# Pooled attention ahead of two MLPs: the attention's products as plain float32 matmuls

## The chip, the cores and the metric

The kernel runs on one core of a Trainium2 chip. The time is the device time in microseconds (us) of one execution. Before the change it is 1802.13 us, the median of three runs (1799.6 to 1802.85).

## The reference

Eight batches of eight heads, 576 tokens and a head size of 64. k and v are first averaged over groups of 8 tokens, so each head attends to 72 positions. Two MLPs follow. All tensors are float32.

```python
pool = 8; Sp = S // pool; scale = 1.0 / np.sqrt(D)
k_p = k.reshape(B, H, Sp, pool, D).mean(axis=3)
v_p = v.reshape(B, H, Sp, pool, D).mean(axis=3)
scores = scale * np.matmul(q, k_p.transpose(0, 1, 3, 2))
scores = scores - np.max(scores, axis=-1, keepdims=True)
attn = np.exp(scores)
attn = attn / (np.sum(attn, axis=-1, keepdims=True) + 1e-09)
x = np.matmul(attn, v_p)                     # -> (B*S, H*D) = 4608 x 512
h = np.maximum(x @ moe_w_in, 0.0)            # 512 -> 2048
x = h * h @ moe_w_out                        # 2048 -> 512
h = x @ moe2_w_in                            # 512 -> 2048
g = np.where(h >= 1, h, np.where(h <= -1, 0.0, (h + 1) ** 2 / 4))
out = g @ moe2_w_out                         # 2048 -> 512
```

## The kernel before

The MLPs work through nine chunks of 512 tokens per layer, 16 blocks of 128 hidden units each (`output` and `hidden`). Every operand of a product is kept as two float32r parts, high and low (`_hi`, `_lo` or index 0 and 1 of `_hl`), and a product is three matmuls: high x high, high x low, low x high. ScalarE rounds out the high part, VectorE subtracts it to get the low part. The attention of a batch is eight units (a pair of heads, half of the tokens); a unit is 9 score matmuls (L696) and 6 value matmuls (L725), with turns through TensorE in between. The first batch's attention runs alone at the start; each later batch's is cut into 27 slots that are put between the MLP's blocks of the chunk before, and each engine goes through the slots in program order. k of two heads stands block-diagonally in `k_bd`, v of each head in a field of 128 columns of which 64 are zero, in `v_pad`.

Of the kernel before, what the change touches and what calls it, by code (L numbers as in the profile page):

```python
# [31 lines left out]
P = 128  # L32
# [26 lines left out]
def attention_two_mlps(nc, q, k, v, w_in, w_out, w_in2, w_out2, out):  # L59
# [29 lines left out]
    with ctx:  # L89
# [16 lines left out]
        q_hl = sb("q_hl", [P, 2, HALF], F32R)  # L106
        probs = sb("probs", [QT, 2, GRP * SP_])
        stat = sb("stat", [QT, 2, 4, GRP])
        pT_hl = sb("pT_hl", [SP_, 2, 2, HALF], F32R)
# [3 lines left out]
        v_sum = sb("v_sum", [SP_, 2, D])  # L113

        k_bd = sb("k_bd", [P, 2, 2 * SP_], F32R)
        v_pad = sb("v_pad", [SP_, 2, 2 * P], F32R)
# [76 lines left out]
        q_hi_done = sem("q_hi_done")  # L193
        q_split = sem("q_split")
        k_hi_done = sem("k_hi_done")
        k_split = sem("k_split")
        v_hi_done = sem("v_hi_done")
        v_split = sem("v_split")
# [9 lines left out]
        p_hi_done = sem("p_hi_done")  # L208
        p_split = sem("p_split")
# [17 lines left out]
        def v_heads(hl):  # L227

            return v_pad[:, hl, :].rearrange("n (x d) -> n x d", d=D)[:, 0:4:3, :]
# [157 lines left out]
        @block.gpsimd  # L387
        def _(pool):
            nc.gpsimd.memset(ident[:], 0.0).then_inc(zeroed, 1)
            nc.gpsimd.memset(half_bias[:], 0.5).then_inc(zeroed, 1)  # L390
            nc.gpsimd.memset(k_bd[:].bitcast(F32), 0.0).then_inc(zeroed, 1)
            nc.gpsimd.memset(v_pad[:].bitcast(F32), 0.0).then_inc(zeroed, 1)
            pool.wait_ge(zeroed, 4)
            nc.gpsimd.affine_select(out=ident[:], in_=ident[:], compare_op=ALU.not_equal, fill=1.0, base=0,
                                    pattern=[[-1, P]], channel_multiplier=1).then_inc(consts_ready, 1)

            def pool_sum(b, n):

                which, hp = KV_ORDER[n]
                raw = kv_raw[:, n % 2]  # L400
                pool.wait_ge(kv_loaded[n % 2], b.times(DMA * KD, DMA * (n // 2 + 1)))
                for i, width in enumerate((POOL * D // 2, POOL * D // 4)):
                    nc.gpsimd.tensor_tensor(raw[:, :, 0:width], raw[:, :, 0:width],  # L403
                                            raw[:, :, width:2 * width], ALU.add).then_inc(kv_add, 1)
                    pool.wait_ge(kv_add, b.times(4 * KD, 2 * n + i + 1))
                if hp or not first_batch(b):

                    pool.wait_ge((k_turned, v_split)[which], b.times(KD, hp))
                nc.gpsimd.tensor_tensor((k_sum, v_sum)[which][:], raw[:, :, 0:D], raw[:, :, D:2 * D],
                                        ALU.add).then_inc(kv_pooled, 1)  # L410

            def attention_slot(b, s):
                u, r = divmod(s, 3)
                if s in KV_POOL_SLOT:
                    pool_sum(b, KV_POOL_SLOT.index(s))
                if r == 2 and u < NU:

                    pool.wait_ge(recip_done, b.times(NU, u + 1))
                    nc.gpsimd.tensor_tensor(groups(probs[:, u % 2, :]), groups(probs[:, u % 2, :]),  # L419
                                            row_stat(u % 2, 3), ALU.mult).then_inc(probs_ready, 1)  # L420

            for s in range(SLOTS):
                attention_slot(At(0), s)
            for s in range(SLOTS):
                attention_slot(At(1), s)
            with pool.Fori(0, (NC - 3) // 2) as i:
                for side in range(2):
                    for s in range(SLOTS):
                        attention_slot(At(2 + side, i, 2), s)
# [3 lines left out]
        def _(act):  # L433
# [8 lines left out]
            def attention_slot(b, s):  # L442
                u, r = divmod(s, 3)
                w = q_unit(b, s)
                if w is not None:
                    act.wait_ge(q_turned, b.times(NU, w + 1))
                    nc.scalar.copy(q_hl[:, 0, :], q_bank(b, w)[:, 0:HALF]).then_inc(q_hi_done, 1)  # L447
                if w is not None and w % 2 == 0:
                    if first_batch(b) and w == 0:
                        act.wait_ge(consts_ready, 1)  # L450
                    for a in range(2):
                        nc.scalar.mul(k_bd[a * D:(a + 1) * D, 0, a * SP_:(a + 1) * SP_],
                                      k_columns(b, w // 2)[a * D:(a + 1) * D, :],
                                      SCORE_SCALE).then_inc(k_hi_done, 1)
                if r == 1 and u < NU:
                    act.wait_ge(shifted, b.times(NU, u + 1))
                    nc.scalar.activation(probs[:, u % 2, :], probs[:, u % 2, :], ACT.Exp).then_inc(exp_done, 1)
# [6 lines left out]
                if (r == 2 and 1 <= u < NU) or s == SLOTS - 2:  # L464
                    w = u - 1
                    act.wait_ge(probs_turned, b.times(NU, w + 1))
                    nc.scalar.copy(pT_hl[:, 0, :, :], prob_banks(b)[0:SP_, :, 0:HALF]).then_inc(p_hi_done, 1)
                if r == 2 and u % 2 == 1:
                    act.wait_ge(kv_pooled, kv_count(b, 1, u // 2))
                    nc.scalar.mul(v_heads(0), v_sum[:], 1.0 / POOL).then_inc(v_hi_done, 1)  # L470
# [71 lines left out]
        def _(dve):  # L542
# [5 lines left out]
            def attention_slot(b, s):  # L548
# [9 lines left out]
                w = q_unit(b, s)  # L558
                if w is not None:
                    dve.wait_ge(q_hi_done, b.times(NU, w + 1))  # L560
                    if w % 2 == 0:
                        dve.wait_ge(k_hi_done, b.times(2 * KD, w + 2))
                    nc.vector.tensor_tensor(q_hl[:, 1, :], q_bank(b, w)[:, 0:HALF], q_hl[:, 0, :].bitcast(F32),  # L563
                                            ALU.subtract).then_inc(q_split, 1)
                if w is not None and w % 2 == 0:
                    for a in range(2):
                        block_at = slice(a * D, (a + 1) * D), slice(a * SP_, (a + 1) * SP_)
                        low = nc.vector.scalar_tensor_tensor(  # L568
                            out=k_bd[block_at[0], 1, block_at[1]], in0=k_columns(b, w // 2)[block_at[0], :],
                            scalar=SCORE_SCALE, in1=k_bd[block_at[0], 0, block_at[1]].bitcast(F32),  # L570
                            op0=ALU.mult, op1=ALU.subtract)
                    low.then_inc(k_split, 1)
# [5 lines left out]
                if (r == 2 and 1 <= u < NU) or s == SLOTS - 2:  # L578
                    w = u - 1
                    dve.wait_ge(p_hi_done, b.times(NU, w + 1))  # L580
                    nc.vector.tensor_tensor(pT_hl[:, 1, :, :], prob_banks(b)[0:SP_, :, 0:HALF],
                                            pT_hl[:, 0, :, :].bitcast(F32), ALU.subtract).then_inc(p_split, 1)
                if r == 2 and u % 2 == 1:
                    dve.wait_ge(v_hi_done, b.times(KD, u // 2 + 1))
                    nc.vector.scalar_tensor_tensor(
                        out=v_heads(1), in0=v_sum[:], scalar=1.0 / POOL,
                        in1=v_heads(0).bitcast(F32), op0=ALU.mult, op1=ALU.subtract).then_inc(v_split, 1)
                if r == 2 and u < NU:
# [4 lines left out]
                    nc.vector.tensor_scalar(stat[:, u % 2, 2, :], stat[:, u % 2, 1, :], EPS, None,  # L593
                                            ALU.add).then_inc(eps_done, 1)
# [83 lines left out]
        def _(pe):  # L678
            def attention_slot(b, s):
# [4 lines left out]
                if r == 1 and u < NU:  # L684

                    pe.wait_ge(q_split, b.times(NU, u + 1))
                    pe.wait_ge(k_split, b.times(KD, u // 2 + 1))
# [6 lines left out]
                    for j in range(NJ):  # L694
                        for n, (left, right) in enumerate(((0, 0), (0, 1), (1, 0))):
                            mm = nc.tensor.matmul(score_bank(b, u)[0:QT, j * 2 * SP_:(j + 1) * 2 * SP_],  # L696
                                                  q_hl[:, left, j * QT:(j + 1) * QT],
                                                  k_bd[:, right, :], start=(n == 0), stop=(n == 2))
                    mm.then_inc(scores_ready, 1)
                w = q_unit(b, s)  # L700
                if w is not None:

                    if later:
                        pe.wait_ge(p_split, b.times(NU, max(w - 1, 0)))
# [12 lines left out]
                if w is not None:  # L717

                    pe.wait_ge(p_split, b.times(NU, w + 1))
                    pe.wait_ge(v_split, b.times(KD, w // 2 + 1))  # L720
                    if w >= 2 and not later:
                        pe.wait_ge(x_split, b.times(NU, w - 1))
                    for a in range(2):
                        for n, (left, right) in enumerate(((0, 0), (0, 1), (1, 0))):
                            mm = nc.tensor.matmul(pv_bank(b, w)[:, 0:HALF],  # L725
                                                  v_pad[:, left, a * P:(a + 1) * P],
                                                  pT_hl[:, right, a, :], start=(a == 0 and n == 0),
                                                  stop=(a == 1 and n == 2))
                    mm.then_inc(pv_ready, 1)
                if (r == 2 and 1 <= u < NU) or s == SLOTS - 2:  # L730
# [8 lines left out]
                    elif w:  # L739
                        pe.wait_ge(p_split, b.times(NU, w))  # L740
# [105 lines left out]
```

## Time and profile before

| | before |
|---|---|
| time, median of 3 | 1802.13 us |
| span of the profiled execution | 1799.2 us |
| PE (TensorE matmul) busy | 1759.1 us, 98% |
| PEld (weight load) busy | 1456.6 us, 81% |
| DVE (VectorE) busy | 856.9 us, 48% |
| ACT (ScalarE) busy | 559.0 us, 31% |
| POOL (GpSimd) busy | 249.6 us, 14% |
| PE busy from 0 to 55 us | 40.31 us |
| PE busy from 200 to 800 us | 588.68 us (196.42 + 196.13 + 196.13) |
| chain that ended last, by engine | PE 88%, DVE 6%, ACT 3%, issue 2%, POOL 1%, DMA 1% |
| granted TensorE clock, all 40 slices | 9 (in tenths of full speed, 9 is 90% or more) |

The profiled execution took 1799.6 us beside its span of 1799.2 us. PE is the matmul part of TensorE; matmuls are pipelined, so a single one's length (its mean of some 390 ns) is longer than the time from one to the next. The spacing of starts in the timeline tells what a matmul occupies. The chain that ended last follows the work back from the last instruction to what released each step.

### The profile page before, as it was taken

To read this page: it belongs to the slowest core of one execution; us is meant where nothing else is said; L and a number is where in the kernel's file an instruction comes from. 1 tells how busy PE (TensorE), PEld (TensorE's weight loads), DVE (VectorE), ACT (ScalarE), POOL (GpSimd) and SP (SyncE) were. 2 spreads that over 40 slices of the span, in tenths; PEclk is the share of its full clock that TensorE was granted. 3 is DMA by queue.
4 is the path that set the end of the run, shared out by engine and by line. 5 is a ranking of instruction groups with operands and counts; after the bars stand their busy time and mean duration, and the time that the engine had idled before them with its cause. 6 is when DMAs were issued, how large, how long until landed. Compare 5 with 4: busy or idle time off the path is not lost.

```text
span 1799.2 us, 22925 instructions
## 1 busy us (share of the span) xinstructions
PE 1759.1 (98%) x8480; PEld 1456.6 (81%) x8480; DVE 856.9 (48%) x1432; ACT 559.0 (31%) x997; POOL 249.6 (14%) x265
## 2 busy tenths in 40 slices
PE   7799999999999999999999999999999999999999
PEld 6688888887888888888888788888888888888887
DVE  6675554545555464553234534343434343434343
ACT  3344333333333333333224422222222222222222
POOL 6242323313233131320000000000000000000000
PEclk9999999999999999999999999999999999999999
DMA  6453323233142422423024402020102010101000
GB/s 182 125 153 121 106 67 116 86 112 87 54 128 73 128 71 62 123 76 130 1 94 138 143 1 71 0 70 0 70 0 70 0 70 0 70 0 70 0 24 24
DMA packets 122441, 131.10 MB, mean 73 GB/s; under 512 B 44032, under 2 KB 76800, under 8 KB 122368
## 3 DMA queue, kind: packets, MB, share of 16 engines
q1 hardware_dynamic: 122368, 130.05, 23.1%
q8 instruction: 55, 0.90, 0.2%
q14 instruction: 18, 0.15, 0.0%
HBM read 82.84 MB, written 47.19 MB: 72 GB/s over the span
## 4 chain that ended last, share of the span: by engine, by line
PE 88%; DVE 6%; ACT 3%; issue 2%; POOL 1%; DMA 1%; DVEq 0%; POOLq 0%; ACTq 0%; SPq 0%
PE ps_h L758 43%; PE ps_y L780 39%; PE ps_a L696 2%; PE ps_a L725 2%; PE ps_a L743 2%; ACT act_f L475 1%; DVE g_hl L605 1%; DVE sq_f L601 1%; DVE q_hl L563 1%; DVE w_lo L545 1%; DVE xo_hl L576 1%; ACT g_hl L477 1%; PE ps_a L712 1%; DVE k_bd L568 0%; ACT q_hl L447 0%
## 5 line engine op out<-in xcount | busy, mean ns | idle before, releaser
L758 PE MATMUL ps_h<-xc,w_hi 128*128 128x512 f32 x2304 | 717.1, 392 | 2.5 <-DMA xc<-attn_out_hl 2.5
L758 PEld LDWEIGHTS ps_h<-xc,w_hi 128*128 128x128 f32 x2304 | 426.6, 188 | 87.2 <-issue 2.8
L758 PE MATMUL ps_h<-xc,w_lo 128*128 128x512 f32 x1152 | 449.7, 390 | 0.0
L780 PE MATMUL ps_y<-w_hi,g_hl 128*128 128x512 f32 x1152 | 378.3, 389 | 3.1 <-DVE stage L625 2.2
L780 PE MATMUL ps_y<-g_hl,w_hi 128*128 128x512 f32 x1152 | 361.5, 395 | 2.5 <-DVE g_hl L605 2.5
L601 DVE TENSOR_TENSOR sq_f<-act_f 128x512 f32<-128x512 f32 x144 | 102.9, 715 | 330.4 <-ACT act_f L475 330.4
L780 PEld LDWEIGHTS ps_y<-w_hi,g_hl 128*128 128x128 f32 x1152 | 216.3, 188 | 48.7 <-DVE stage L625 2.6
L758 PEld LDWEIGHTS ps_h<-xc,w_lo 128*128 128x128 f32 x1152 | 216.3, 188 | 46.2
L482 ACT ACTIVATE act_f<-act_f,half_bias 128x512 f32<-128x512 f32 x144 | 104.3, 724 | 478.1 <-DVE act_f L612 478.1
L780 PEld LDWEIGHTS ps_y<-g_hl,w_hi 128*128 128x128 f32 x1152 | 211.0, 189 | 42.9 <-DVE g_hl L605 3.2
L780 PE MATMUL ps_y<-g_hl,w_lo 128*128 128x512 f32 x576 | 225.3, 391 | 0.0
L780 PE MATMUL ps_y<-w_lo,g_hl 128*128 128x512 f32 x576 | 224.1, 389 | 0.0
L612 DVE TENSOR_SCALAR act_f<-ps_h 128x512 f32<-128x512 f32 x144 | 99.5, 691 | 249.9 <-PE ps_h L758 249.9
L475 ACT ACTIVATE act_f<-ps_h 128x512 f32<-128x512 f32 x144 | 86.1, 598 | 361.4 <-PE ps_h L758 361.4
L403 POOL TENSOR_TENSOR kv_raw<-kv_raw 72x512 f32<-72x512 f32 (+1 forms) x128 | 155.3, 1213 | 122.3 <-DMA kv_raw<-in_k 117.3
L615 DVE TENSOR_TENSOR act_f<-ps_h,act_f 128x512 f32<-128x512 f32 x144 | 99.7, 693 | 113.9 <-ACT act_f L482 113.9
L618 DVE TENSOR_TENSOR g_hl<-act_f,g_hl 128x512 fp32r<-128x512 f32 x144 | 99.8, 693 | 98.9 <-ACT g_hl L485 98.9
L605 DVE TENSOR_TENSOR g_hl<-sq_f,g_hl 128x512 fp32r<-128x512 f32 x144 | 126.3, 877 | 6.3 <-DVE sq_f L601 0.4
L780 PEld LDWEIGHTS ps_y<-g_hl,w_lo 128*128 128x128 f32 x576 | 108.5, 188 | 23.6
L780 PEld LDWEIGHTS ps_y<-w_lo,g_hl 128*128 128x128 f32 x576 | 108.1, 188 | 22.4
L485 ACT CAST g_hl<-act_f 128x512 fp32r<-128x512 f32 x144 | 89.4, 621 | 109.3 <-DVE act_f L615 109.3
L419 POOL TENSOR_TENSOR probs<-probs,stat 96x432 f32<-96x432 f32 x64 | 62.2, 971 | 415.7 <-DVE stat L596 415.7
(60 smaller groups left out, 1084.2 us busy)
## 6 DMA issues: line engine op xcount, KB each, us to landing
attn_out_hl<-xo_hl SPq DMA_DIRECT2D x64, 288.0 KB, 2.3
xc<-attn_out_hl SPq DMA_DIRECT2D x36, 512.0 KB, 3.7
mlp_out_hl<-stage SPq DMA_DIRECT2D x36, 512.0 KB, 4.3
xc<-mlp_out_hl SPq DMA_DIRECT2D x36, 512.0 KB, 5.8
kv_raw<-in_k SPq DMA_DIRECT2D x32, 288.0 KB
q_raw<-in_q SPq DMA_DIRECT2D x128, 72.0 KB, 2.1
kv_raw<-in_v SPq DMA_DIRECT2D x32, 288.0 KB
out<-stage SPq DMA_DIRECT2D x36, 256.0 KB, 2.1
```

The source lines that it names most:

```text
L403: nc.gpsimd.tensor_tensor(raw[:, :, 0:width], raw[:, :, 0:width], raw[:, :, width:2 * width], ALU.add).then_inc(kv_add, 1)
L419: nc.gpsimd.tensor_tensor(groups(probs[:, u % 2, :]), groups(probs[:, u % 2, :]), row_stat(u % 2, 3), ALU.mult).then_inc(probs_ready, 1)
L475: nc.scalar.activation(act_f[:, f % 2, :], ps_h[:, f % 2, :], ACT.Relu).then_inc(relu_done, 1)
L482: nc.scalar.activation(act_f[:, f % 2, :], act_f[:, f % 2, :], ACT.Square, bias=half_bias[:, 0:1], scale=0.5).then_inc(ramp_done, 1)
L485: nc.scalar.copy(g_hl[:, f % 2, 0, :], act_f[:, f % 2, :]).then_inc(g_hi_done, 1)
L601: nc.vector.tensor_tensor(sq_f[:, f % 2, :], act_f[:, f % 2, :], act_f[:, f % 2, :], ALU.mult).then_inc(square_done, 1)
L605: nc.vector.tensor_tensor(g_hl[:, f % 2, 1, :], sq_f[:, f % 2, :], g_hl[:, f % 2, 0, :].bitcast(F32), ALU.subtract).then_inc(g_ready, 1)
L612: nc.vector.tensor_scalar(act_f[:, f % 2, :], ps_h[:, f % 2, :], 1.0, -1.0, ALU.min, ALU.max).then_inc(clip_done, 1)
L615: nc.vector.tensor_tensor(act_f[:, f % 2, :], ps_h[:, f % 2, :], act_f[:, f % 2, :], ALU.max).then_inc(bend_done, 1)
L618: nc.vector.tensor_tensor(g_hl[:, f % 2, 1, :], act_f[:, f % 2, :], g_hl[:, f % 2, 0, :].bitcast(F32), ALU.subtract).then_inc(g_ready, 1)
L758: mm = nc.tensor.matmul(ps_h[:, f % 2, :], left[:, f, kd * P:(kd + 1) * P], xc[:, buf, right, kd, :], start=(kd == 0 and n == 0), stop=(kd ...
L780: mm = nc.tensor.matmul(ps_y[:, m, :], left, right, start=(f == 0 and n == 0), stop=(f == NF - 1 and n == 2))
```

## The change

The score and value products take plain float32 operands, and one matmul stands where three stood: 3 score matmuls and 2 value matmuls a unit. The low parts of q, k, the turned probabilities and v are no longer made, on VectorE, nor the high part of v, on ScalarE. The score scale moves into the exponential's `scale`, the pooling's division into the reciprocal's argument. GpSimd writes the pooled v straight into `v_pad`, whose two slots now alternate by pair of heads. The attention output is still split in two (`xo_hl`).

```diff
-        q_hl = sb("q_hl", [P, 2, HALF], F32R)
+        q_t = sb("q_t", [P, HALF])
-        pT_hl = sb("pT_hl", [SP_, 2, 2, HALF], F32R)
+        p_t = sb("p_t", [SP_, 2, HALF])
-        v_sum = sb("v_sum", [SP_, 2, D])
-
-        k_bd = sb("k_bd", [P, 2, 2 * SP_], F32R)
-        v_pad = sb("v_pad", [SP_, 2, 2 * P], F32R)
+        v_pad = sb("v_pad", [SP_, 2, 2 * P])
+
+        k_bd = sb("k_bd", [P, 2 * SP_])
...
         # gpsimd
-                if hp or not first_batch(b):
-
-                    pool.wait_ge((k_turned, v_split)[which], b.times(KD, hp))
-                nc.gpsimd.tensor_tensor((k_sum, v_sum)[which][:], raw[:, :, 0:D], raw[:, :, D:2 * D],
-                                        ALU.add).then_inc(kv_pooled, 1)
+                if which == 0 and (hp or not first_batch(b)):
+                    pool.wait_ge(k_turned, b.times(KD, hp))
+                if which == 1 and (hp >= 2 or not first_batch(b)):
+                    pool.wait_ge(pv_ready, b.times(NU, 2 * (hp - 1)))
+                nc.gpsimd.tensor_tensor(k_sum[:] if which == 0 else v_heads(hp % 2), raw[:, :, 0:D],
+                                        raw[:, :, D:2 * D], ALU.add).then_inc(kv_pooled, 1)
...
         # scalar
-                    nc.scalar.copy(q_hl[:, 0, :], q_bank(b, w)[:, 0:HALF]).then_inc(q_hi_done, 1)
+                    nc.scalar.copy(q_t[:], q_bank(b, w)[:, 0:HALF]).then_inc(q_copied, 1)
...
-                    nc.scalar.activation(probs[:, u % 2, :], probs[:, u % 2, :], ACT.Exp).then_inc(exp_done, 1)
+                    nc.scalar.activation(probs[:, u % 2, :], probs[:, u % 2, :], ACT.Exp,
+                                         scale=SCORE_SCALE).then_inc(exp_done, 1)
...
-                    nc.scalar.copy(pT_hl[:, 0, :, :], prob_banks(b)[0:SP_, :, 0:HALF]).then_inc(p_hi_done, 1)
-                if r == 2 and u % 2 == 1:
-                    act.wait_ge(kv_pooled, kv_count(b, 1, u // 2))
-                    nc.scalar.mul(v_heads(0), v_sum[:], 1.0 / POOL).then_inc(v_hi_done, 1)
+                    nc.scalar.copy(p_t[:], prob_banks(b)[0:SP_, :, 0:HALF]).then_inc(p_copied, 1)
...
         # vector
-                w = q_unit(b, s)
-                if w is not None:
-                    dve.wait_ge(q_hi_done, b.times(NU, w + 1))
-                    if w % 2 == 0:
-                        dve.wait_ge(k_hi_done, b.times(2 * KD, w + 2))
-                    nc.vector.tensor_tensor(q_hl[:, 1, :], q_bank(b, w)[:, 0:HALF], q_hl[:, 0, :].bitcast(F32),
-                                            ALU.subtract).then_inc(q_split, 1)
-                if w is not None and w % 2 == 0:
-                    for a in range(2):
-                        block_at = slice(a * D, (a + 1) * D), slice(a * SP_, (a + 1) * SP_)
-                        low = nc.vector.scalar_tensor_tensor(
-                            out=k_bd[block_at[0], 1, block_at[1]], in0=k_columns(b, w // 2)[block_at[0], :],
-                            scalar=SCORE_SCALE, in1=k_bd[block_at[0], 0, block_at[1]].bitcast(F32),
-                            op0=ALU.mult, op1=ALU.subtract)
-                    low.then_inc(k_split, 1)
...
-                if (r == 2 and 1 <= u < NU) or s == SLOTS - 2:
-                    w = u - 1
-                    dve.wait_ge(p_hi_done, b.times(NU, w + 1))
-                    nc.vector.tensor_tensor(pT_hl[:, 1, :, :], prob_banks(b)[0:SP_, :, 0:HALF],
-                                            pT_hl[:, 0, :, :].bitcast(F32), ALU.subtract).then_inc(p_split, 1)
-                if r == 2 and u % 2 == 1:
-                    dve.wait_ge(v_hi_done, b.times(KD, u // 2 + 1))
-                    nc.vector.scalar_tensor_tensor(
-                        out=v_heads(1), in0=v_sum[:], scalar=1.0 / POOL,
-                        in1=v_heads(0).bitcast(F32), op0=ALU.mult, op1=ALU.subtract).then_inc(v_split, 1)
...
         # tensor
                     for j in range(NJ):
-                        for n, (left, right) in enumerate(((0, 0), (0, 1), (1, 0))):
-                            mm = nc.tensor.matmul(score_bank(b, u)[0:QT, j * 2 * SP_:(j + 1) * 2 * SP_],
-                                                  q_hl[:, left, j * QT:(j + 1) * QT],
-                                                  k_bd[:, right, :], start=(n == 0), stop=(n == 2))
+                        mm = nc.tensor.matmul(score_bank(b, u)[0:QT, j * 2 * SP_:(j + 1) * 2 * SP_],
+                                              q_t[:, j * QT:(j + 1) * QT], k_bd[:], start=True, stop=True)
...
                     for a in range(2):
-                        for n, (left, right) in enumerate(((0, 0), (0, 1), (1, 0))):
-                            mm = nc.tensor.matmul(pv_bank(b, w)[:, 0:HALF],
-                                                  v_pad[:, left, a * P:(a + 1) * P],
-                                                  pT_hl[:, right, a, :], start=(a == 0 and n == 0),
-                                                  stop=(a == 1 and n == 2))
+                        mm = nc.tensor.matmul(pv_bank(b, w)[:, 0:HALF], v_pad[:, (w // 2) % 2, a * P:(a + 1) * P],
+                                              p_t[:, a, :], start=(a == 0), stop=(a == 1))
```

## Rows read from the trace of the kernel before

**Rows 1.** Timeline of PE, mid-kernel: start us, length us, engine, line, operation.
```profile
515.46 0.91 PE L696 MATMUL ps_a<-k_bd,q_hl 128*96 128x144 f32 x9
516.21 0.67 PE L780 MATMUL ps_y<-g_hl,w_hi 128*128 128x512 f32 x2
...
529.56 1.04 PE L725 MATMUL ps_a<-pT_hl,v_pad 72*128 72x288 f32 x6
530.43 0.63 PE L780 MATMUL ps_y<-g_hl,w_hi 128*128 128x512 f32 x2
```

**Rows 2.** Waits of PE, 55 to 800 us: total us, times, longest us.
```profile
PE ps_a L696 <- DVE xo_hl L576: 10.6, 21, 0.6
```

**Rows 3.** Chain that ended last, 0 to 55 us: start us, us, what.
```profile
16.11 0.47 DVE q_hl L563
...
22.39 0.75 DVE pT_hl L581
...
24.15 0.91 POOL probs L419
```

More of the change, by code:

```diff
@@ L192, in attention_two_mlps @@
         k_turned = sem("k_turned")
[L193 to L198, printed above, removed]
+        q_copied = sem("q_copied")
+        k_copied = sem("k_copied")
         scores_ready = sem("scores_ready")
@@ L207, in attention_two_mlps @@
         probs_turned = sem("probs_turned")
-        p_hi_done = sem("p_hi_done")
-        p_split = sem("p_split")
+        p_copied = sem("p_copied")
         pv_ready = sem("pv_ready")
@@ L225, in row_stat, with v_heads @@
             return stat[:, par, i, :].unsqueeze(2).to_broadcast([QT, GRP, SP_])
-        def v_heads(hl):
-            return v_pad[:, hl, :].rearrange("n (x d) -> n x d", d=D)[:, 0:4:3, :]
+        def v_heads(slot):
+            return v_pad[:, slot, :].rearrange("n (x d) -> n x d", d=D)[:, 0:4:3, :]
         def chunk_slots(f, side):
@@ L390, in _ @@
             nc.gpsimd.memset(half_bias[:], 0.5).then_inc(zeroed, 1)
-            nc.gpsimd.memset(k_bd[:].bitcast(F32), 0.0).then_inc(zeroed, 1)
-            nc.gpsimd.memset(v_pad[:].bitcast(F32), 0.0).then_inc(zeroed, 1)
+            nc.gpsimd.memset(k_bd[:], 0.0).then_inc(zeroed, 1)
+            nc.gpsimd.memset(v_pad[:], 0.0).then_inc(zeroed, 1)
             pool.wait_ge(zeroed, 4)
@@ L451, in attention_slot @@
                     for a in range(2):
-                        nc.scalar.mul(k_bd[a * D:(a + 1) * D, 0, a * SP_:(a + 1) * SP_],
-                                      k_columns(b, w // 2)[a * D:(a + 1) * D, :],
-                                      SCORE_SCALE).then_inc(k_hi_done, 1)
+                        nc.scalar.copy(k_bd[a * D:(a + 1) * D, a * SP_:(a + 1) * SP_],
+                                       k_columns(b, w // 2)[a * D:(a + 1) * D, :]).then_inc(k_copied, 1)
                 if r == 1 and u < NU:
                     act.wait_ge(shifted, b.times(NU, u + 1))
-                    nc.scalar.activation(probs[:, u % 2, :], probs[:, u % 2, :], ACT.Exp).then_inc(exp_done, 1)
+                    nc.scalar.activation(probs[:, u % 2, :], probs[:, u % 2, :], ACT.Exp,
+                                         scale=SCORE_SCALE).then_inc(exp_done, 1)
                 w = pv_unit(b, s)
@@ L592, in attention_slot @@
                     dve.wait_ge(sum_done, b.times(NU, u + 1))
-                    nc.vector.tensor_scalar(stat[:, u % 2, 2, :], stat[:, u % 2, 1, :], EPS, None,
-                                            ALU.add).then_inc(eps_done, 1)
+                    nc.vector.tensor_scalar(stat[:, u % 2, 2, :], stat[:, u % 2, 1, :], EPS, float(POOL),
+                                            ALU.add, ALU.mult).then_inc(eps_done, 1)
                     dve.wait_ge(eps_done, b.times(NU, u + 1))
@@ L684, in attention_slot @@
                 if r == 1 and u < NU:
-                    pe.wait_ge(q_split, b.times(NU, u + 1))
-                    pe.wait_ge(k_split, b.times(KD, u // 2 + 1))
+                    pe.wait_ge(q_copied, b.times(NU, u + 1))
+                    pe.wait_ge(k_copied, b.times(2 * KD, 2 * (u // 2 + 1)))
                     if u >= 2 and later:
@@ L703, in attention_slot @@
                     if later:
-                        pe.wait_ge(p_split, b.times(NU, max(w - 1, 0)))
+                        pe.wait_ge(p_copied, b.times(NU, max(w - 1, 0)))
                     if w % 2 == 0:
@@ L717, in attention_slot @@
                 if w is not None:
-                    pe.wait_ge(p_split, b.times(NU, w + 1))
-                    pe.wait_ge(v_split, b.times(KD, w // 2 + 1))
+                    pe.wait_ge(p_copied, b.times(NU, w + 1))
+                    pe.wait_ge(kv_pooled, kv_count(b, 1, w // 2))
                     if w >= 2 and not later:
@@ L739, in attention_slot @@
                     elif w:
-                        pe.wait_ge(p_split, b.times(NU, w))
+                        pe.wait_ge(p_copied, b.times(NU, w))
                     for a in range(2):
```

## The prediction

> TensorE bounds the kernel: it is busy 98% of the span and has the chain of waits almost to itself. Outside the first 55 us, what the attention costs is therefore mostly the TensorE time of its products, inserted between the MLP's.
>
> There are 64 units (8 batches of 8), 56 of them behind the start. In the middle of the kernel a unit's nine score products take 516.21 - 515.46 = 0.75 us, 83 ns each for 144 columns, and its six value products 0.87 us, 145 ns each for 288 columns [rows 1]. The granted clock is 1.0 there, that is 2.4 GHz, so the columns alone would be 60 and 120 ns.
>
> The change issues three and two instead. No row shows what such a product costs. My estimate: a float32 product made of two halves on each side, with none left out, is four passes where the kernel now runs three. At the spacing of the rows that is 12 x 83 = 1.00 us and 8 x 145 = 1.16 us, 0.54 us more in a unit, 30 us over 56. If the passes inside one instruction follow one another without gaps, it is 12 x 60 = 0.72 and 8 x 120 = 0.96 us, 0.06 us more, 3 us in all. I take 22 us.
>
> The Trainium skill ("FP8 and Floating Point Precision", TensorE Precision Notes) says that true FP32 takes four passes through the array. No run here shows that yet.
>
> Against it: VectorE loses q's and k's second halves ahead of the attention output's, and TensorE waited 10.6 us for that output [rows 2]. I take back 7 us. In the start the chain goes through VectorE's second half of the turned probabilities, 0.75 us, in five of the units, and through that of q, 0.47 us [rows 3]. GpSimd's 0.91 us and its pooling stay on the chain [rows 3], so I take 4 us.
>
> Sum: 1802 + 22 - 7 - 4 = 1813 us.
>
> The strongest way to end faster: gapless passes cost only the 3 us while both savings are had in full, 1802 + 3 - 8 - 5 = 1792 us. On the other side weight loads that a float32 product doesn't hide would add to all five products.
>
> I predict 1813 us, 1793 to 1842. Chances: faster 0.22, the same 0.12, slower 0.66.

## The result and the profile after

The kernel after takes 1792.30 us (median of four runs, 1791.74 to 1793.95), where the kernel before took 1800.87 us in the same comparison. The ratio is 0.9953 (95% interval 0.9939 to 0.9967): 8.6 us faster, a gain of half a per cent. The two profiled executions, from which everything below is read, lie 7.0 us apart in their spans.

| | before | after |
|---|---|---|
| span of the profiled execution | 1799.2 us | 1792.2 us |
| PE busy | 1759.1 us | 1758.9 us |
| DVE busy | 856.9 us | 760.9 us |
| ACT busy | 559.0 us | 551.2 us |
| POOL busy | 249.6 us | 236.1 us |
| chain that ended last: PE, DVE | 88%, 6% | 95%, 2% |
| granted clock, 20 to 40 us and 40 to 55 us | 1.00, 1.00 | 0.83, 0.69 |

TensorE is busy for the same time in a shorter span. VectorE lost 96 us of work, and its share of the chain fell from 6% to 2%. First the products. The timeline of PE in the middle of the kernel after answers to [rows 1] (start us, length us, engine, line, operation):

```profile
509.01 0.90 PE L662 MATMUL ps_a<-k_bd,q_t 128*96 128x144 f32 x6
509.65 0.72 PE L742 MATMUL ps_y<-g_hl,w_hi 128*128 128x512 f32 x2
510.21 0.40 PE L742 MATMUL ps_y<-g_hl,w_lo 128*128 128x512 f32 x1
...
523.18 0.41 PE L677 MATMUL ps_a<-ident,q_raw 96*128 96x96 f32 x3
523.43 1.16 PE L689 MATMUL ps_a<-p_t,v_pad 72*128 72x288 f32 x4
524.21 0.84 PE L742 MATMUL ps_y<-g_hl,w_hi 128*128 128x512 f32 x2
524.89 0.39 PE L742 MATMUL ps_y<-g_hl,w_lo 128*128 128x512 f32 x1
```

A plain float32 product has two records: 6 for three products, 4 for two. The starts behind such a group are shifted into the group that follows (`x2` takes 0.56 and 0.68 us to the next start, 0.46 us is usual), so the fair measure goes to the third matmul behind it, less the usual 0.46 us. The lines of before that are needed for the same measure:

```profile
516.72 0.39 PE L780 MATMUL ps_y<-g_hl,w_lo 128*128 128x512 f32 x1
...
529.37 0.41 PE L712 MATMUL ps_a<-ident,q_raw 96*128 96x96 f32 x3
...
530.90 0.40 PE L780 MATMUL ps_y<-g_hl,w_lo 128*128 128x512 f32 x1
```

Scores: 516.72 - 515.46 - 0.46 = 0.80 us before, 510.21 - 509.01 - 0.46 = 0.74 us after. Turn of q and values together, taken as one since the turn's matmuls run into the values' first: 530.90 - 529.37 - 0.46 = 1.07 us before, 524.89 - 523.18 - 0.46 = 1.25 us after. A unit's products cost 0.12 us more, 7 us in 56 units. Over the 53 or 54 units between 80 and 800 us where this can be read, the medians are 0.80 and 0.745 us for the scores and 0.89 and 1.01 us for the values alone, so the place is typical. The time came from elsewhere. PE's waits from 55 to 800 us after, which answer to [rows 2] (engine, tile, line, what it waited for, total us, times, longest us):

```profile
PE ps_a L705 <- DVE probs L548: 5.0, 7, 1.4
PE ps_y L742 <- DVE g_hl L572: 2.4, 1, 2.4
PE ps_h L720 <- DMA xc<-attn_out_hl: 1.3, 1, 1.3
```

The 21 waits ahead of the scores are gone. One of them in the timeline of before:

```profile
532.98 0.39 PE L780 MATMUL ps_y<-g_hl,w_lo 128*128 128x512 f32 x1
533.91 0.28 PE L696 MATMUL ps_a<-k_bd,q_hl 128*96 128x144 f32 x1 [0.54 <-DVE xo_hl L576]
```

From start to start it is 0.93 us where 0.23 is usual: 0.70 us lost. The view of the waits counts 0.54, since it begins at the modelled end of a pipelined matmul. By the starts, 15 of the 21 lose 0.70 us, three 0.74 and three 0.39, so waits that the view sums to 10.6 us cost 13.9 us.

The beginning of the chain that ended last, and the places where the MLP's first value rows start and the eighth chunk's output is taken, first of before and then of after:

```profile
65.78 4.68 PE ps_y L780 x12
...
836.75 2.48 DVE L625 TENSOR_TENSOR stage<-ps_y,stage 128x512 fp32r<-128x512 f32 x4
```

```profile
62.80 4.58 PE ps_y L742 x12
...
828.18 2.48 DVE L592 TENSOR_TENSOR stage<-ps_y,stage 128x512 fp32r<-128x512 f32 x4
```

The start is 3.0 us shorter in these two executions. The stretch that holds the seven later batches' attention, from the first mark to the second, is 771.0 us before and 765.4 us after: 5.6 us. Behind it TensorE does the same work in both, but the rest of the span is 962.4 us before and 964.0 us after, 1.6 us longer. Both have a wait of TensorE of 2.17 us for VectorE's `stage` there. Behind it the granted clock stays at 1.00 before (starts some 0.23 us apart), while after it is 0.83 from 1005 to 1015 us, and TensorE's matmuls start 0.43 us apart:

```profile
1008.56 1.05 PE L742 MATMUL ps_y<-w_hi,g_hl 128*128 128x512 f32 x2
1009.41 0.63 PE L742 MATMUL ps_y<-w_lo,g_hl 128*128 128x512 f32 x1
```

So 3.0 + 5.6 - 1.6 is the 7.0 us between the spans.

The chain of the start, after, against [rows 3] (start us, us, what):

```profile
20.90 0.91 POOL probs L414
21.81 1.24 POOL kv_raw L397
...
25.87 7.31 DMA attn_out_hl<-xo_hl
...
35.20 4.88 DMA kv_raw<-in_v
```

VectorE's 0.75 us steps are out of it, and transfers are in: a store of the attention output takes 7.31 us to land. TensorE is busy for 13.69 us from 20 to 40 us, where it was busy for 19.55 before, and its granted clock is lower there and up to 55 us (the table's last line). So part of the start's matmuls run at the lower level, 1.2 GHz, where none did before; what that costs was not measured apart.

### The profile page after: what moved, and what is told of

It is laid out like the page before. It is cut to its first block, busy times and chain, and to the rows that moved or that the text cites. A ratio compares the mean times of both kernels' runs of the same rounds, so it can differ in the third digit from the quotient of the medians.

```text
span 1792.2 us, 21966 instructions
## 1 busy us (share of the span) xinstructions
PE 1758.9 (98%) x8160; PEld 1446.2 (81%) x8160; DVE 760.9 (42%) x1208; ACT 551.2 (31%) x965; POOL 236.1 (13%) x265
## 4 chain that ended last, share of the span: by engine, by line
PE 95%; DVE 2%; DMA 1%; ACT 1%; POOL 1%; issue 0%; SPq 0%; ACTq 0%; POOLq 0%
PE ps_h L720 44%; PE ps_y L742 43%; PE ps_a L689 3%; PE ps_a L662 2%; PE ps_a L705 2%; PE ps_a L677 1%; DVE sq_f L568 1%; DMA attn_out_hl<-xo_hl 1%; POOL kv_raw L397 0%; DVE probs L548 0%; DMA kv_raw<-in_v 0%; ACT act_f L467 0%; DVE stat L546 0%; DVE w_lo L537 0%; DMA xc<-attn_out_hl 0%
## 5 line engine op out<-in xcount | busy, mean ns | idle before, releaser
L742 PE MATMUL ps_y<-g_hl,w_hi 128*128 128x512 f32 x1152 | 371.1, 403 | 2.5 <-DVE g_hl L572 2.4
L568 DVE TENSOR_TENSOR sq_f<-act_f 128x512 f32<-128x512 f32 x144 | 112.3, 780 | 419.4 <-ACT act_f L467 419.4
L397 POOL TENSOR_TENSOR kv_raw<-kv_raw 72x512 f32<-72x512 f32 (+1 forms) x128 | 135.7, 1060 | 137.0 <-DMA kv_raw<-in_k 129.9
L572 DVE TENSOR_TENSOR g_hl<-sq_f,g_hl 128x512 fp32r<-128x512 f32 x144 | 109.2, 758 | 5.8
```

The lines of the kernel that those rows point to most:

```text
L568: nc.vector.tensor_tensor(sq_f[:, f % 2, :], act_f[:, f % 2, :], act_f[:, f % 2, :], ALU.mult).then_inc(square_done, 1)
L572: nc.vector.tensor_tensor(g_hl[:, f % 2, 1, :], sq_f[:, f % 2, :], g_hl[:, f % 2, 0, :].bitcast(F32), ALU.subtract).then_inc(g_ready, 1)
L742: mm = nc.tensor.matmul(ps_y[:, m, :], left, right, start=(f == 0 and n == 0), stop=(f == NF - 1 and n == 2))
```

## Why the waits ahead of the scores went: the first look

The score matmuls wait for the attention output's low part, which VectorE makes, behind whatever stands ahead of it there. VectorE in the timeline of before, then GpSimd:

```profile
527.37 0.75 DVE L581 TENSOR_TENSOR pT_hl<-ps_a,pT_hl 72x576 fp32r<-72x576 f32 x1 [1.51 <-ACT pT_hl L467]
528.04 0.28 DVE L585 SCALAR_TENSOR_TENSOR v_pad<-v_sum,v_pad 72x128 fp32r<-72x128 f32 x1
...
530.86 1.66 DVE L605 TENSOR_TENSOR g_hl<-sq_f,g_hl 128x512 fp32r<-128x512 f32 x1
532.45 0.45 DVE L563 TENSOR_TENSOR q_hl<-ps_a,q_hl 128x288 fp32r<-128x288 f32 x1
532.81 0.46 DVE L568 SCALAR_TENSOR_TENSOR k_bd<-ps_a,k_bd 64x72 fp32r<-64x72 f32 x2
533.31 0.46 DVE L576 TENSOR_TENSOR xo_hl<-ps_a,xo_hl 128x288 fp32r<-128x288 f32 x1
...
530.20 2.92 POOL L403 TENSOR_TENSOR kv_raw<-kv_raw 72x512 f32<-72x512 f32 x2
```

The same place after:

```profile
523.94 0.98 DVE L568 TENSOR_TENSOR sq_f<-act_f 128x512 f32<-128x512 f32 x1 [2.61 <-ACT act_f L467]
524.96 0.83 DVE L572 TENSOR_TENSOR g_hl<-sq_f,g_hl 128x512 fp32r<-128x512 f32 x1
525.71 0.45 DVE L553 TENSOR_TENSOR xo_hl<-ps_a,xo_hl 128x288 fp32r<-128x288 f32 x1
...
522.28 2.10 POOL L397 TENSOR_TENSOR kv_raw<-kv_raw 72x512 f32<-72x512 f32 x2
```

Two things differ. The low parts of q and k (0.86 us up to the output's subtraction) are gone. And `g_hl` takes 0.83 us, not 1.66: before, GpSimd's two pooling adds run beside it, and they are lengthened too, 2.92 for 2.10 us. After, they start earlier: the low parts of the probabilities and of v (some 0.9 us of VectorE, which waits for ScalarE's high part before them) no longer stand ahead of the sum and the reciprocal that GpSimd's normalising waits for. From the end of the exponential to the start of the normalising it is 2.9 us before and 1.1 us after. The overlap is not gone altogether, since `sq_f` now takes 0.98 us where 0.69 is usual; the two operations together take 1.81 us, not 2.35. Which of the two took the waits away is what the first experiments ask.

## Experiments

### Each half of the change alone

Scores plain, values split (`q_hl`, `k_bd` as after; `pT_hl`, `v_pad`, `v_sum` as before):

```diff
+                        mm = nc.tensor.matmul(score_bank(b, u)[0:QT, j * 2 * SP_:(j + 1) * 2 * SP_],
+                                              q_t[:, j * QT:(j + 1) * QT], k_bd[:], start=True, stop=True)
...
                         for n, (left, right) in enumerate(((0, 0), (0, 1), (1, 0))):
                             mm = nc.tensor.matmul(pv_bank(b, w)[:, 0:HALF],
                                                   v_pad[:, left, a * P:(a + 1) * P],
```

> Only the scores change: three plain float32 matmuls, no low parts of q and k; the values keep their six float32r matmuls and the low parts of p and v. Theory (the time came from TensorE's waits for VectorE's queue, in which the low parts of q and k stood ahead of the attention output's; the plain value products cost time): products 56 x (0.75 - 0.80) = -3 us, waits ahead of the scores -15 us, start -1 us: 1801 - 19 = 1782 us, faster than the full change at 1792. Rival A (the plain products themselves are what is cheaper, waits don't matter): only the 3 us of the scores, 1797 us. Rival B (the waits went because GpSimd's adds slid away from VectorE's g_hl subtraction, not because of the low parts): 1797 us as well, with the waits ahead of the scores still there.

Measured: 1784.29 us, ratio 0.9908 (0.9891 to 0.9924), 2 us over the theory's number. The waits ahead of the scores are gone from its trace.

Values plain, scores split, the other half:

```diff
                         for n, (left, right) in enumerate(((0, 0), (0, 1), (1, 0))):
                             mm = nc.tensor.matmul(score_bank(b, u)[0:QT, j * 2 * SP_:(j + 1) * 2 * SP_],
                                                   q_hl[:, left, j * QT:(j + 1) * QT],
...
+                        mm = nc.tensor.matmul(pv_bank(b, w)[:, 0:HALF], v_pad[:, (w // 2) % 2, a * P:(a + 1) * P],
+                                              p_t[:, a, :], start=(a == 0), stop=(a == 1))
```

> Only the values change: two plain float32 matmuls, GpSimd writes v into the padded tile, no low parts of p and v; the scores keep nine float32r matmuls and the low parts of q and k. Theory: products 56 x 0.17 = +9 us, the waits ahead of the scores stay (0.7 us in 21 units), the start gives 2 us: 1801 + 7 = 1808 us, slower than before. Rival A: faster than before, 1797 us or less. Rival B: the waits ahead of the scores are gone, since GpSimd's work is what this half moves: 1801 + 9 - 15 - 2 = 1793 us.

Measured: 1796.94 us, ratio 0.9973 (0.9962 to 0.9983). That is rival A's time, and of rival B it has the missing waits; it is not the theory's 1808. PE's waits:

```profile
PE ps_a L680 <- DVE xo_hl L570: 2.0, 3, 0.7
```

Three are left of 21, with the low parts of q and k in place. VectorE and GpSimd at the same spot:

```profile
530.23 0.84 DVE L589 TENSOR_TENSOR g_hl<-sq_f,g_hl 128x512 fp32r<-128x512 f32 x1
...
527.57 2.08 POOL L399 TENSOR_TENSOR kv_raw<-kv_raw 72x512 f32<-72x512 f32 x2
```

The collision with `g_hl` is gone at this place, and that was enough. The expectation's mistake was to hold one cause for the only one.

### VectorE's low parts of q and k, without and with the plain products

The kernel before without them:

```diff
-                    nc.vector.tensor_tensor(q_hl[:, 1, :], q_bank(b, w)[:, 0:HALF], q_hl[:, 0, :].bitcast(F32),
-                                            ALU.subtract).then_inc(q_split, 1)
...
-                                                  q_hl[:, left, j * QT:(j + 1) * QT],
-                                                  k_bd[:, right, :], start=(n == 0), stop=(n == 2))
+                                                  q_hl[:, 0, j * QT:(j + 1) * QT],
+                                                  k_bd[:, 0, :], start=(n == 0), stop=(n == 2))
```

> The kernel before without VectorE's low parts of q and k; the nine float32r score matmuls all stay, and read the high parts in place of the low ones (so the low x high terms are left out). TensorE's work is that of before. Theory: the waits ahead of the scores go, -15 us, start -1 us: 1785 us. Rival A: 1801 us. Rival B: 1799 to 1801 us, waits still there.

Measured: 1787.48 us, ratio 0.9923 (0.9907 to 0.9940). The waits ahead of the scores are gone (the largest wait of PE in the stretch is now that of the turned probabilities):

```profile
PE ps_a L728 <- DVE probs L556: 4.8, 7, 1.4
```

So taking away this cause alone is enough too.

The kernel after with them:

```diff
+        q_low = sb("q_low", [P, HALF], F32R)
+        k_low = sb("k_low", [P, 2 * SP_], F32R)
...
+                    nc.vector.tensor_tensor(q_low[:], q_bank(b, w)[:, 0:HALF], q_t[:],
+                                            ALU.subtract).then_inc(q_split, 1)
...
-                    pe.wait_ge(q_copied, b.times(NU, u + 1))
+                    pe.wait_ge(q_split, b.times(NU, u + 1))
```

> The kernel after, and VectorE still makes the low parts of q and k into tiles that nobody reads; the scores wait for them as before. TensorE's work is that of after. Theory: the waits ahead of the scores come back, 10 to 15 us: 1802 to 1807 us. Rivals A and B: 1792 to 1794 us.

Measured: 1797.11 us, ratio 0.9976 (0.9966 to 0.9985), 5 us over the kernel after. Between the two expectations: only three waits come back.

```profile
PE ps_a L681 <- DVE xo_hl L572: 2.1, 3, 0.7
```

The three waits are less than the 5 us. Its profiled execution is 2.9 us longer than that of the kernel after, and its first value row comes 1.5 us later, at 64.32 us. The rest is open.

### The collision with GpSimd, by itself

```diff
-                for i, width in enumerate((POOL * D // 2, POOL * D // 4)):
+                for i, width in enumerate((32, 16)):
```

> The kernel before, but GpSimd's two wide pooling adds (72x512 and 72x256 outputs) are cut to 72x64 and 72x32, so part of the averaging is left out. VectorE's and TensorE's work is that of before, low parts and all. Theory, as it stands now: the waits ahead of the scores have two causes that need each other, the queue of low parts on VectorE and the collision of GpSimd's adds with VectorE's g_hl subtraction (1.66 us where 0.69 is usual); taking either away removes them. So here the g_hl subtraction is back at 0.7 us, and 18 or more of the 21 waits ahead of the scores are gone, 12 to 15 us, and the start is shorter by up to 8 us as GpSimd's adds were on its chain: 1778 to 1789 us. Rival (the queue of low parts alone makes the waits, whatever GpSimd does): waits as before, only the start shorter, 1793 us or more.

Measured: 1779.68 us, ratio 0.9872 (0.9852 to 0.9892).

```profile
PE ps_a L696 <- DVE xo_hl L576: 0.8, 3, 0.3
```

`g_hl` takes 0.69 us at all four places between 505 and 535 us. The low parts of q and k still stand ahead of the output's, and the waits are down to 0.8 us. The wait of 0.70 us was the end of a sum, 0.86 us of q and k plus 0.97 us of collision; taking either away leaves nothing of it. With shorter adds GpSimd's own queue is shorter too, so this run alone doesn't tell the collision from an earlier GpSimd; the queue of VectorE in the trace of before, where `g_hl` stands directly ahead of q's low part, does. The gain is also more than the waits ahead of the scores: those ahead of the turns of the probabilities, 2.1 us before, are gone from its view, and the first value row comes 2.5 us earlier.

### What a plain product costs

```diff
-                    for a in range(2):
+                    for a in (0, 1, 0, 1):
                         mm = nc.tensor.matmul(pv_bank(b, w)[:, 0:HALF], v_pad[:, (w // 2) % 2, a * P:(a + 1) * P],
```

> The kernel after, with the pair of value matmuls issued twice in a row (the second pair overwrites the first, so the result is the same). It prices a plain float32 product of 288 columns on the path. Four gapless passes: 56 x 8 x 120 ns = 54 us behind the start, and 0 to 15 us in it, where the clock is partly at half: 1846 to 1861 us. Four passes with the gaps of the float32r ones (145 ns each): 65 us, 1857 to 1875 us. Cheaper than four passes (three): 40 us, 1833 to 1845 us.

Measured: 1847.77 us, ratio 1.0250 (1.0229 to 1.0271); its span is 1843.5 us, 51.3 us over that of the kernel after, and its stretch of the seven later batches 817.2 us, 51.8 us over it.

```profile
506.91 2.10 PE L689 MATMUL ps_a<-p_t,v_pad 72*128 72x288 f32 x8
...
509.31 0.39 PE L742 MATMUL ps_y<-g_hl,w_lo 128*128 128x512 f32 x1
```

That is a little under the 54 us of four gapless passes, and far from the other two. Four products take 509.31 - 506.91 - 0.46 = 1.94 us, 0.485 each. 288 columns at 2.4 GHz are 0.12 us, so that is four passes with hardly a gap.

### Weights of 64 columns

```diff
-                        mm = nc.tensor.matmul(pv_bank(b, w)[:, 0:HALF], v_pad[:, (w // 2) % 2, a * P:(a + 1) * P],
-                                              p_t[:, a, :], start=(a == 0), stop=(a == 1))
+                        mm = nc.tensor.matmul(pv_bank(b, w)[a * D:(a + 1) * D, 0:HALF],
+                                              v_pad[:, (w // 2) % 2, a * (P + D):a * (P + D) + D],
+                                              p_t[:, a, :], start=True, stop=True)
```

> The kernel after, but the weights of a value matmul are the 64 columns of v of its own head, and each of the two matmuls writes its own 64 partitions; the zero columns aren't loaded or multiplied. If a plain float32 matmul costs its four passes over the 288 moving columns whatever the number of weight columns: 1791 to 1793 us, the same as after. If the two heads' matmuls run side by side, since they use different columns of the array: up to 56 x 0.48 = 27 us less, 1765 us.

Measured: 1785.89 us, ratio 0.9904 (0.9887 to 0.9920). 6 us less than after, neither the same nor the 27.

```profile
520.13 0.41 PE L677 MATMUL ps_a<-ident,q_raw 96*128 96x96 f32 x3
520.48 0.71 PE L689 MATMUL ps_a<-p_t,v_pad 72*64 72x288 f32 x4
...
521.69 0.40 PE L743 MATMUL ps_y<-g_hl,w_lo 128*128 128x512 f32 x1
```

Turn and values take 521.69 - 520.13 - 0.46 = 1.10 us, not 1.25. The Trainium skill ("TensorEngine Tiling (Array Packing)", Tiling Modes) says that different tiles of the array can load weights and multiply in parallel. Here 0.15 us of some 0.96 were saved; two heads side by side throughout would have saved 0.48. So if the two ran side by side, then only in part; which passes did is not shown. The weight loads have 64 columns too, not 128, and the two causes were not told apart.

### The start

Five kernels, all meant for the first 60 us: weight loads later, the last attention slot ahead of the weight splits, both on the kernel with plain scores alone, and values plain in the first batch only (once as it is, once with both edits).

```diff
-                if 4 <= s < 12 and s % 2 == 0:
-                    load_w((s - 4) // 2, w_in, w_out, (s - 4) // 2)
+                if 12 <= s < 20 and s % 2 == 0:
+                    load_w((s - 12) // 2, w_in, w_out, (s - 12) // 2)
```

> The kernel after, with the first layer's first four weight loads (1 MB in all at each half of the start) issued by the loading queue from slot 12 to 18 of the first batch instead of 4 to 10. It asks where the rest of the start's gain went. Theory: VectorE's and ScalarE's saved work made the start wait for transfers instead: a store of the attention output took 7.3 us to land beside the weight loads and held the loading queue; with the weights later it lands in some 2 to 3 us, and the first value row of the MLP comes 2 to 5 us earlier than its 62.8 us: 1787 to 1790 us. Rival (GpSimd's additions and TensorE set the start, the store's landing hides behind them): 1791 to 1793 us.

Measured: 1792.01 us, ratio 0.9945 (0.9929 to 0.9962), the same as after. Its first value row comes at 65.03 us, not earlier but 2.2 us later than after. The chain goes through later stores instead:

```profile
36.27 6.46 DMA attn_out_hl<-xo_hl
...
44.27 5.07 DMA attn_out_hl<-xo_hl
```

```diff
-            for s in range(SLOTS - 1):
+            for s in range(SLOTS):
                 attention_slot(At(0), s)
             split_w(0)
             split_w(1)
-            attention_slot(At(0), SLOTS - 1)
             split_w(2)
```

> The kernel after, with the first batch's last attention slot ahead of the splits of the first two weight blocks on ScalarE and VectorE, not behind them. In the trace of after the last output's low part waits for ScalarE's w_hi (1.05 us) and two of VectorE's w_lo (2.36 us); its store and the load of x (2.2 and 4.2 us) come after that, time in which the splits can run. The start should be shorter by 3 us: 1789 us. If the splits then end last instead: 1791 to 1792 us.

Measured: 1793.18 us, ratio 0.9953 (0.9936 to 0.9969), the same. The splits end last instead, and TensorE then has 21 matmuls to run before the first hidden block is done. They take 0.31 us each, where 0.23 is usual at the full clock: the granted clock of this kernel is 0.50 from 40 to 55 us and 0.79 from 55 to 70.

```profile
53.62 1.24 DVE w_lo L536
...
54.90 6.51 PE ps_h L718 x21
```

Both edits on the kernel with plain scores and split values:

> Plain scores and split values (1784 us), with both edits of the start: weight loads from slot 12 on, last attention slot ahead of the splits. If the start's chain with split values goes through VectorE and GpSimd more than through the transfers, only the second edit tells: 1781 us. If both tell: 1778 us.

Measured: 1786.73 us, ratio 0.9916 (0.9899 to 0.9932): nothing gained over 1784.29. The first value row comes at 67.63 us, where it was 65.24.

Values plain in the first batch, split in the seven later ones:

```diff
+                        if not later:
+                            mm = nc.tensor.matmul(pv_bank(b, w)[:, 0:HALF],
+                                                  v_0[:, (w // 2) % 2, a * P:(a + 1) * P],
+                                                  p_0[:, a, :], start=(a == 0), stop=(a == 1))
+                            continue
```

> Plain float32 scores in all batches; values plain in the first batch (the start) and as three float32r passes, with low parts of p and v on VectorE, in the seven later ones. Theory: the time with plain scores and split values (1784) less what the plain values gave in the start (first value row of the MLP at 62.8 us after the full change, 65.2 us with split values): 1782 us. Rival (with plain values in the start GpSimd and the transfers set its length, and the rest is given back in the first chunk): 1784 us.

Measured: 1786.66 us, ratio 0.9909 (0.9893 to 0.9926). Its MLP starts as late as with split values:

```profile
65.22 5.49 PE ps_y L784 x12
```

The same with both edits of the start:

> Plain scores, values plain in the first batch and split in the later ones (1786.7 us), with both edits of the start. Theory: plain values in the start gained nothing before since the transfers ended the waits; with the transfers out of the way they do: 1777 us, 1 to 3 us under the kernel with split values in the start. Rival: the same as that kernel, within 1 us, or slower, since batch 1 is disturbed.

Measured: 1785.02 us, ratio 0.9907 (0.9891 to 0.9924), not the 1777 of the theory, though its first value row comes at 62.97 us. The five kernels between 1784.3 and 1786.7 us can't be told apart. What decides the start's length was not found: kernels with VectorE's work of after had their first value row between 62.8 and 65.2 us. One rival stands untested beside the transfers: in all five kernels of this section the granted clock was 0.50 or 0.61 from 40 to 55 us, where it was 1.00 before, so a gain in waits could have been paid back in slower matmuls.

## Why the prediction was wrong

It said slower, 1813 us; the kernel is faster, 1792.3 us against 1800.9.

The step that failed is the weighing of its two large terms: it put 22 us on the plain products, which cost 7, and took back 7 us of TensorE's waits for VectorE, where the net return was 11, so the sum had the wrong sign.

The main cause of the gain: VectorE lost work, and with it went 21 waits of TensorE ahead of the score matmuls, most of 0.70 us, 14 us in all. Nearly all of them were made by two things together: VectorE's low parts of q and k ahead of the output's, and GpSimd's adds that lengthened the subtraction before them. The change took away the first and moved the second. The plain products themselves cost time, 7 us. Taken alone, plain scores brought the kernel to 1784.3 us; plain values alone brought it to 1796.9.

Point by point:

- TensorE bounds the kernel behind the start, and what its products cost there is paid: right, nearly in full. With the value matmuls issued twice, the stretch of the seven later batches grew by 51.8 us, where four passes of 120 ns over 56 units' two extra products are 54 us.
- The price of a plain float32 product: the mechanism was right, the size was off. It was forecast as four passes, with 22 us in all, chosen without a row between passes that keep the float32r matmuls' gaps (30 us) and gapless ones (3 us), nearer the first. Measured are 0.74 us for three score products, where nine float32r matmuls took 0.80, and 1.25 us for the turn of q and two value products, where it was 1.07 with six: 0.12 us a unit, 7 us in 56. The passes inside one instruction follow one another nearly without gaps, 0.485 us for 4 x 0.12. This term was 15 us too large. The Trainium skill's four passes for true FP32 ("FP8 and Floating Point Precision", TensorE Precision Notes) agree with that 0.485 us.
- What TensorE gets back from VectorE: right in kind, sized at 7 us out of 10.6 that the view of the waits showed. All of it came back, and by the spacing of starts it was 14 us. The view measures from the modelled end of a pipelined matmul, which lies 0.16 us behind the time at which the next could have started, in each of the 21. Two single waits, 1.1 us together, went as well, and some 3 us were given back: TensorE's waits for VectorE ahead of the turns of the probabilities went from 2.1 to 5.0 us.
- Why the waits went: the prediction named the low parts of q and k ahead of the output's. Leaving them out alone, with all nine score matmuls kept (the low parts replaced by the high ones), brought the kernel to 1787.5 us. But they were not the only cause. GpSimd's pooling adds ran beside VectorE's `g_hl` subtraction and lengthened it from 0.69 to 1.66 us. With those adds cut short and all low parts kept, the waits fell from 10.6 to 0.8 us, and the kernel took 1779.7 us. In the full change the low parts of the probabilities and of v go too, GpSimd starts its adds earlier and mostly misses `g_hl` (0.83 us). Taking either cause away was enough, so putting the low parts of q and k back onto the changed kernel brought back 3 waits and 5 us (1797.1 us), not all 21. The prediction had only the first cause.
- The start was sized at 4 us, and the two profiles show 3.0. VectorE's 0.75 us steps did leave its chain (there were four of them, not the five that the prediction counts), but the chain now goes through a store that takes 7.31 us to land, and the granted clock is 0.83 and 0.69 in stretches where it was 1.00. How much of the 3.0 us is the change's is not shown: with the same work of VectorE, other kernels began the MLP up to 2.4 us later, and moving the weight loads or the splits gained nothing.
- A term that the prediction did not have: behind the attention, the granted clock was 0.83 for 10 us around a wait of TensorE of 2.17 us, where it had been 1.00, and that part of the span was 1.6 us longer.
- The sum of the measured terms, 7 - 14 - 1 + 3 behind the start, -3 in it and 1.6 at the end, is -6 us, where the two profiled executions differ by 7.0 and the medians by 8.6. The error of the forecast was 15 us in the first term and 4 us, net, in the second. The prediction's sentence on a faster end, 1792 us with gapless passes and both savings in full, had the mechanism and the time, but the time in part by luck: it had 3 us for the products where 7 were measured, 8 for the waits where it was 11, and 5 for the start where it was 3. It was given too little weight.

Where the Trainium skill bears on the collision: "SBUF — State Buffer", Who interferes with whom, has VectorE and GpSimd share one port pair under an exclusive lock. The trace agrees: both got longer, the subtraction by 0.97 us and the two adds by 0.82 us, and their ends follow one another as if they took turns. The first add, begun at 530.20 us, ends at 531.97, the subtraction, begun at 530.86, at 532.52, which is 0.55 us later, and the second add, begun at 532.05, at 533.12.

Making only the scores plain is better than the full change, 1784.3 us (ratio to before 0.9908, 0.9891 to 0.9924, against 0.9953, 0.9939 to 0.9967): the scores gain 0.06 us a unit by it and the values lose 0.18. The score passes' gain alone would be 3 us; the rest is mostly again the waits ahead of the scores. With the values' weights cut to the 64 columns of their own head the full change comes to 1785.9 us.

## What to carry to other kernels

Where an engine is busy 98% of the time, its few short waits are still worth adding up, by the spacing of starts and not by the idle time of the view. A wait is the end of a sum along another engine's queue; look at each term, also for one that is longer than its usual length because of a neighbour. When two causes make one wait only together, an experiment that removes one of them and finds the wait gone shows that this one is needed, not that it is the only cause. One plain float32 product against three split ones is a trade of four gapless passes for three with gaps: in this kernel it won a little with a moving operand of 144 columns and lost with one of 288. And the granted clock can differ between two kernels where their work is the same: read it for each stretch before and after.

## What had not been expected of the hardware

- A plain float32 matmul shows as two records, and its four passes run at 0.485 us for 288 columns, where a float32r matmul of 288 columns took 145 ns in the kernel before.
- GpSimd adds of 72x512 and 72x256 beside a VectorE subtraction of 128x512 lengthened both: 0.69 to 1.66 us on VectorE, 2.10 to 2.92 us on GpSimd.
- Behind the same wait of 2.17 us of TensorE, the granted clock stayed at 1.00 from 1010 to 1020 us in one kernel and fell to 0.83 from 1005 to 1015 us in the other, which cost 1.6 us.
- Two plain matmuls of 64 weight columns, on different columns of the array, took 0.15 us less than two of 128.
